# Attention and two MLPs in one kernel: new order of the first loads, alpha transposed on TensorE, value products per head

## The edit

Three things. The loads stand in another order: the constants come before the first value loads, the first windows before the first summaries, the first group's output weights behind the last windows, and keys and values of jobs 5 to 7 are threaded between the later weight groups. Alpha is loaded as 16 rows of 128 and transposed by TensorE into a bank that VectorE copies from. The value product writes, per head, only the 64 rows of its own result, so that all six units of both heads fill one bank densely, and one copy and one subtraction of 128x384 take the place of four each of 64x192.

```diff
     vs_raw0 = place("vs_raw0", [P, BLOCK * D], offset=top)
     y_raw = place("y_raw", [P, 2, KD, CH])
     prelu_alpha = place("prelu_alpha", [P, FT])
+    alpha_rows = place("alpha_rows", [P, P])
     ab = place("ab", [P, 6])
     one_eps = place("one_eps", [P, 1])
     ident = place("ident", [P, P])
...
         def sem(name):
             return ctx.enter_context(nc.semaphore(name))
 
-        consts_loaded = sem("consts_loaded")
+        consts_loaded, alpha_loaded = sem("consts_loaded"), sem("alpha_loaded")
+        pe_alpha, dve_alpha = sem("pe_alpha"), sem("dve_alpha")
 
         k0_loaded = [sem(f"k0_loaded{p}") for p in range(NPAIR)]
         q0_loaded = [sem(f"q0_loaded{p}") for p in range(NPAIR)]
...
                 sp.dma_start(vs_raw[g][0:4 * NB, :],
                              v[g // 2, 4 * (g % 2):4 * (g % 2) + 4].rearrange("h (n j) d -> (h n) (j d)", j=BLOCK)).then_inc(vs_loaded[g], 16)
 
-            def load_w(m, n):
+            def load_w_in(m, n):
 
                 if m:
                     sp.wait_ge(pe_h, LAST + WG * (n + 1))
                 for f in range(WG * n, WG * (n + 1)):
                     sp.dma_start(w_in_raw[:, f, :, :], w_in_v[m][:, f, :, :]).then_inc(w_in_loaded[n], 16)
+
+            def load_w_out(m, n):
+
                 if m:
                     sp.wait_ge(pe_o, LAST + WG * (n + 1))
                 fs = slice(WG * n, WG * (n + 1))
                 sp.dma_start(w_out_raw[:, fs, :], w_out_v[m][:, fs, :]).then_inc(w_out_loaded[n], 16)
 
+            def load_w(m, n):
+                load_w_in(m, n)
+                load_w_out(m, n)
+
             load_first_keys(0)
+            sp.dma_start(alpha_rows[0:FT, :], alpha.rearrange("(f p) -> f p", p=P)).then_inc(alpha_loaded, 16)
             load_first_keys(1)
             load_v_blocks(0)
             load_first_keys(2)
             load_v_blocks(1)
             load_first_keys(3)
+            sp.dma_start(ab[:, 0:4], a_coef.rearrange("(o n) -> o n", o=1).broadcast_to([P, 4])).then_inc(consts_loaded, 16)
+            sp.dma_start(ab[:, 4:6], b_coef.rearrange("(o n) -> o n", o=1).broadcast_to([P, 2])).then_inc(consts_loaded, 16)
             load_first_edges()
+            load_first_windows(0)
             load_first_summaries(0)
-            load_first_windows(0)
             load_first_windows(1)
-            load_w(0, 0)
+            load_w_in(0, 0)
             load_first_windows(2)
             load_first_summaries(1)
             load_first_windows(3)
+            load_w_out(0, 0)
             load_keys(4)
             load_w(0, 1)
-            sp.dma_start(prelu_alpha[:, :], alpha.rearrange("(f p) -> p f", p=P),
-                         allow_slow_non_contiguous=True).then_inc(consts_loaded, 16)
-            sp.dma_start(ab[:, 0:4], a_coef.rearrange("(o n) -> o n", o=1).broadcast_to([P, 4])).then_inc(consts_loaded, 16)
-            sp.dma_start(ab[:, 4:6], b_coef.rearrange("(o n) -> o n", o=1).broadcast_to([P, 2])).then_inc(consts_loaded, 16)
             load_w(0, 2)
+            load_keys(5)
+            load_values(4)
             load_w(0, 3)
-            load_values(4)
             load_w(0, 4)
+            load_w(0, 5)
+            load_values(5)
+            load_w(0, 6)
+            load_keys(6)
+            load_w(0, 7)
             load_v_blocks(2)
-            load_keys(5)
-            load_w(0, 5)
-            load_w(0, 6)
-            load_values(5)
-            load_w(0, 7)
+            load_values(6)
+            load_keys(7)
             load_v_blocks(3)
-            for j in range(NPAIR + 2, JOBS):
+            load_values(7)
+            for j in range(NPAIR + 4, JOBS):
                 load_keys(j)
                 load_values(j)
             for n in range(FT // WG):
...
             for f in range(FT):
                 split_w_in(f)
                 split_w_out(0, f)
-                if f in (5, 11):
-                    summarise_values(2 + f // 8)
+                if f in (11, 15):
+                    summarise_values(2 + f // 15)
 
             for f in range(FT - LW):
                 split_w_out(1, f)
...
                             act.wait_ge(pe_v, 2 * (j - 1) + g + 1)
                         copy(pt[0:KU, g * GU:(g + 1) * GU, :].rearrange("p u c -> p (u c)"), bk[g][0:KU, 0:GU * P]).then_inc(act_pt, 1)
                 elif stage == PV:
-                    for g in range(2):
-                        act.wait_ge(pe_v, 2 * j + g + 1)
-                        if c >= 2:
-                            act.wait_ge(pe_h, (c - 1) * FT)
-                        for h in range(2):
-                            rows = slice(h * QT, (h + 1) * QT)
-                            last = copy(x_hi[rows, c % 2, p, g * GU * QT:(g + 1) * GU * QT].rearrange("p (u r) -> p u r", u=GU),
-                                        bk[g][rows, 0:GU * P].rearrange("p (u r) -> p u r", u=GU)[:, :, rows])
-                        last.then_inc(act_x, 1)
+                    act.wait_ge(pe_v, 2 * (j + 1))
+                    if c >= 2:
+                        act.wait_ge(pe_h, (c - 1) * FT)
+                    copy(x_hi[:, c % 2, p, :], bk[0][:, 0:CH]).then_inc(act_x, 1)
 
             def slot(c, f, n):
 
...
                 if (j, stage) in FIRST_WEIGHTS:
                     weights(0, split)
                     split += 1
-            act.wait_ge(consts_loaded, 48)
+            act.wait_ge(consts_loaded, 32)
             act.activation(ab[:, 4:6], ab[:, 4:6], ACT.Abs).then_inc(act_ab, 1)
             act.wait_ge(act_ab, 1)
 
...
                         dve.tensor_tensor(probs[:, s, us, :], bk[g][:, 0:GU * KU].rearrange("p (u k) -> p u k", u=GU),
                                           prec[:, s, us].unsqueeze(2).broadcast_to([P, GU, KU]), ALU.mult).then_inc(dve_p, 1)
                 elif stage == PV:
-                    for g in range(2):
-                        dve.wait_ge(act_x, 2 * j + g + 1)
-                        for h in range(2):
-                            rows, xs = slice(h * QT, (h + 1) * QT), slice(g * GU * QT, (g + 1) * GU * QT)
-                            last = dve.tensor_tensor(x_lo[rows, chunk(j) % 2, p, xs].rearrange("p (u r) -> p u r", u=GU),
-                                                     bk[g][rows, 0:GU * P].rearrange("p (u r) -> p u r", u=GU)[:, :, rows],
-                                                     x_hi[rows, chunk(j) % 2, p, xs].bitcast(F32).rearrange("p (u r) -> p u r", u=GU),
-                                                     ALU.subtract)
-                        last.then_inc(dve_x, 1)
+                    dve.wait_ge(act_x, j + 1)
+                    dve.tensor_tensor(x_lo[:, chunk(j) % 2, p, :], bk[0][:, 0:CH], x_hi[:, chunk(j) % 2, p, :].bitcast(F32),
+                                      ALU.subtract).then_inc(dve_x, 1)
 
             def slot(c, f, n):
                 for j, stage in stages(c, f, n):
...
 
             for j, stage in FIRST_JOBS:
                 attention(j, stage)
-            dve.wait_ge(consts_loaded, 48)
+                if (j, stage) == (0, KX):
+                    dve.wait_ge(pe_alpha, 1)
+                    dve.tensor_copy(prelu_alpha[:, :], acc[3][:, 0:FT]).then_inc(dve_alpha, 1)
+            dve.wait_ge(dve_alpha, 1)
 
             def g1_low(i):
                 dve.wait_ge(act_g, i + 1)
...
                     if first:
                         pe.wait_ge(k0_loaded[p], 32)
                     else:
-                        pe.wait_ge(dve_x, 2 * before + 1)
+                        pe.wait_ge(dve_x, before + 1)
                         pe.wait_ge(k_loaded, 32 * (j - NPAIR + 1))
                     transposes(bk[0], k_raw, k_raw0, n, 4).then_inc(pe_k, 1)
                     if first:
                         pe.wait_ge(q0_loaded[p], 32)
                     else:
-                        pe.wait_ge(dve_x, 2 * before + 2)
+                        pe.wait_ge(act_pt, 2 * before + 2)
                         pe.wait_ge(q_loaded, 32 * (j - NPAIR + 1))
                     transposes(bk[1], q_raw, q_raw0, P, QTILES).then_inc(pe_q, 1)
                 elif stage == KX and half(j) == 0:
...
                     for g in range(2):
                         pe.wait_ge(act_pt, 2 * j + g + 1)
                         for u in range(g * GU, (g + 1) * GU):
-
-                            values = vw0[0:KU, u, heads(p), :] if first else vw[0:KU, s, u, :, :]
-                            last = pe.matmul(bk[g][:, (u - g * GU) * P:(u - g * GU + 1) * P],
-                                             values.rearrange("p h d -> p (h d)"), pt[0:KU, u, :],
-                                             start=True, stop=True)
+                            for h in range(2):
+                                rows = slice(h * QT, (h + 1) * QT)
+                                values = vw0[0:KU, u, 2 * p + h, :] if first else vw[0:KU, s, u, h, :]
```

(12 more changed lines are left out.)

## The program it belongs to

```python
# q, k, v: (2, 8, 768, 64); w_in: (512, 2048), w_out: (2048, 512), twice; all float32
def _attn_ref(q, k, v):
    block, window = (32, 16)
    k_sum = k.reshape(B, H, nb, block, D).max(axis=3)
    v_sum = v.reshape(B, H, nb, block, D).mean(axis=3)
    scores_l = scale * np.matmul(q, k.transpose(0, 1, 3, 2))
    mask_l = np.abs(pos[:, None] - pos[None, :]) < window
    scores_s = scale * np.einsum('bhsd,bhnd->bhsn', q, k_sum)
    scores_s = scores_s + np.log(block)
    scores_l_m = np.where(mask_l, scores_l, -1000000000.0)
    a = softmax(np.concatenate([scores_l_m, scores_s], axis=-1))
    v_all = np.concatenate([v, v_sum], axis=2)
    return np.matmul(a, v_all)

def _moe_ref(x, w_in, w_out, alpha):
    h = x @ w_in
    g = np.maximum(h, 0.0) + alpha * np.minimum(h, 0.0)
    return g @ w_out

def _moe2_ref(x, w_in, w_out, a, b):
    h = x @ w_in
    P = a[0] + a[1] * h + a[2] * h**2 + a[3] * h**3
    Q = 1.0 + np.abs(b[0]) * np.abs(h) + np.abs(b[1]) * h**2
    return (P / (Q + 1e-06)) @ w_out

x = attn(q, k, v)            # heads side by side: (1536, 512)
out = _moe2_ref(_moe_ref(x))
```

## Where the time went without the edit

| | |
|---|---|
| time, median of 3 (lowest to highest) | 640.69 us (640.65 to 644.03) |
| profiled execution, time and span | 642.14 us, span 640.3 us |
| busy: PE, DVE, ACT, POOL | 616.4 (96%), 429.9 (67%), 330.1 (52%), 197.3 (31%) us |
| PE busy in 0 to 70 us, by tens | 4.0, 8.3, 6.6, 6.2, 8.4, 9.1, 8.1 us |
| PE busy, 70 to 350 us | 280.0 us |
| granted clock, mean | 0.997 |
| read from and written to memory | 32.58 MB, 3.15 MB |

### Its profile

The page is one execution under the profiler, slowest core; times in us unless marked ns, Lnnn a source line. Parts: engine busy times, 40 slices in busy tenths (PEclk is TensorE's granted clock), DMA queues, the critical chain, the costliest instruction groups (busy, mean ns, idle before and its releaser), DMA issues.

```text
span 640.3 us, 9900 instructions
## 1 busy us (share of the span) xinstructions
PE 616.4 (96%) x3504; PEld 585.6 (91%) x3504; DVE 429.9 (67%) x992; ACT 330.1 (52%) x838; POOL 197.3 (31%) x217
## 2 busy tenths in 40 slices
PE   5778999999999999999999999999999999999998
PEld 4768899999999999999999989999999999999996
DVE  3756555656565546565555589877887788887775
ACT  4677544343333433333233287666655676557654
POOL 4544993000000000000132357443344433444331
PEclk9989999999999999999999999999999999999999
DMA  8879951122112220201244410000000010001001
GB/s 169 193 150 271 274 104 24 36 61 62 35 27 49 48 46 6 49 1 31 70 132 132 131 34 1 1 1 34 16 2 0 2 50 1 1 1 50 2 0 50
DMA packets 82209, 37.55 MB, mean 59 GB/s; under 512 B 59760, under 2 KB 76144, under 8 KB 81776
## 3 DMA queue, kind: packets, MB, share of 16 engines
q1 hardware_dynamic: 82160, 36.92, 23.3%
HBM read 32.58 MB, written 3.15 MB: 56 GB/s over the span
## 4 chain that ended last, share of the span: by engine, by line
PE 88%; SPq 9%; DVE 1%; DMA 1%; issue 1%; ACT 0%
PE acc L860 14%; PE acc L858 14%; PE acc L859 14%; PE hid L858 10%; PE hid L860 10%; PE hid L859 10%; PE att L858 4%; PE att L860 4%; PE att L859 3%; SPq L255 3%; PE att L847 2%; PE att L826 2%; PE att L794 1%; PE att L833 1%; SPq L304 1%; DMA q_raw<-in_q_dram 1%
## 5 line engine op out<-in xcount | busy, mean ns | idle before, releaser
L858 PE MATMUL hid<-x_hi,w_in_hi 128*128 128x384 f32 x384 | 130.5, 340 | 2.5 <-DVE g_lo L707 1.8
L859 PE MATMUL hid<-x_lo,w_in_hi 128*128 128x384 f32 x384 | 129.2, 336 | 0.0
L860 PE MATMUL hid<-x_hi,w_in_lo 128*128 128x384 f32 x384 | 129.1, 336 | 0.0
L435 POOL TENSOR_TENSOR w_out_lo<-w_out_raw,w_out_hi 128x512 fp32r<-128x512 f32 x32 | 41.2, 1289 | 247.0 <-ACT w_out_hi L463 246.7
L858 PE MATMUL acc<-g_hi,w_out_hi 128*128 128x384 f32 x256 | 90.6, 354 | 0.0
L453 POOL TENSOR_SCALAR qpart<-habs,ab 128x384 f32<-128x384 f32 x64 | 43.9, 686 | 143.1 <-ACT poly L608 142.5
L860 PE MATMUL acc<-g_hi,w_out_lo 128*128 128x384 f32 x256 | 86.7, 339 | 0.0
L859 PE MATMUL acc<-g_lo,w_out_hi 128*128 128x384 f32 x256 | 86.5, 338 | 0.0
L463 ACT ACTIVATE g_hi<-hid 128x384 fp32r<-128x384 f32 x96 | 48.3, 503 | 62.1 <-PE acc L860 54.5
L707 DVE TENSOR_TENSOR g_lo<-hid,g_hi 128x384 fp32r<-128x384 f32 x64 | 35.5, 555 | 65.8 <-ACT g_hi L463 65.8
L858 PEld LDWEIGHTS hid<-x_hi,w_in_hi 128*128 128x128 f32 x384 | 72.2, 188 | 4.4 <-issue 2.1
(11 more groups left out here) (132 smaller groups left out, 1218.5 us busy)
## 6 DMA issues: line engine op xcount, KB each, us to landing
w_in_raw<-in_moe_w_in_dram SPq DMA_DIRECT2D x32, 256.0 KB, 4.3
w_out_raw<-in_moe_w_out_dram SPq DMA_DIRECT2D x16, 512.0 KB, 4.2
vw<-in_v_dram SPq DMA_DIRECT2D x32, 120.0 KB, 3.2
q_raw<-in_q_dram SPq DMA_DIRECT2D x32, 96.0 KB, 2.9
vs_raw<-in_v_dram SPq DMA_DIRECT2D x4, 768.0 KB, 7.2
out_dram<-out_sb SPq DMA_DIRECT2D x12, 256.0 KB, 2.0
k_raw<-in_k_dram SPq DMA_DIRECT2D x16, 104.0 KB
k_raw<-in_k_dram SPq DMA_DIRECT2D x16, 100.0 KB
```

What stands on the lines that cost most here:

```text
L435: pool.tensor_tensor(w_out_lo[:, f, :], w_out_raw[:, f, :], w_out_hi[f][:, :].bitcast(F32), ALU.subtract).then_inc(pool_w_out, 1)
L858: pe.matmul(dst, lhs[0], rhs[0], start=start, stop=False)
L859: pe.matmul(dst, lhs[0], rhs[1], start=False, stop=False)
L860: return pe.matmul(dst, lhs[1], rhs[0], start=False, stop=stop)
```

## A guess before measuring

It took TensorE's own work as the bound from about 70 us, and chains of transfers and small operations before. Terms 3.3 - 1.7 - 1.0 - 1.9 + 2.6 + 0.1 gave +1.4 us, so 642.0 us, range 637 to 646.5.

## Timing with the edit

Faster: a run takes 0.67% less time than it did.

The changed kernel takes 636.76 us (median of 11 runs, 635.87 to 638.18) against 640.69 us (11 runs, 639.08 to 644.03) before: the ratio is 0.9933, 95% interval 0.9917 to 0.9948. It is faster by 0.5 to 0.8%. The profiled execution took 636.76 us, its span is 635.0 us against 640.3 before; the profiled execution of before, 642.14 us, lies 1.4 us over its median, so differences of the two traces (5.3 us) are somewhat larger than that of the medians (3.9 us).

A forecast was written before the change was run, and what follows sets the result against it.

The forecast's parts named there:

- 0.2 us more a job for the doubled number: Value products, 24 half-width instructions instead of 12: 0.2 us more a job, over twelve saturated jobs and one before, +2.6 us.
- strongest way to the other side: Output weights land by 35 us, half-width products cost nothing: about 4.5 us gained, 636; faster by over 0.5% had 0.26.
- -1.7 us for the splits: Behind pair 3's product, one dense copy and one subtraction replace four of each: about -1.7 us.
- Late output weights: First output weights issued at about 34.5 us instead of 27.8 delay ScalarE's copy and pair 2's value product: +3.3 us.
- Constants and keys: Without the scattered alpha load, constants come in time before the third hidden tile, -1.0 us; job 5's keys too, -1.9 us.
- forecast for the order: New load order: late output weights +3.3 us, constants in time -1.0 us, job 5's keys in time -1.9 us.

## Afterwards

### Why the prediction was wrong

**The outcome.** The kernel became 3.9 us faster (640.7 to 636.8 us) where 1.4 us slower was forecast. The main cause is that the value product became cheaper on TensorE. In the stretch where TensorE is the limit, a job's product took 1.26 us to the next instruction before (12 instructions, 128 stationary and 128 moving columns) and takes 0.85 us after (24 instructions, 64 by 64). Of the 0.41 us, 0.10 go into a longer gap ahead of the first of them (from the start of the instruction before it to its own start: 0.17 us before, 0.27 us after), so 0.31 us stay. Eleven jobs lie between the end of job 4's product (the last job to run ahead of the loop) and the second MLP: 3.4 us. In the two traces that stretch shrank by 5.5 us, from 303.2 to 297.7; the rest is, but for 0.2 us, the 1.9 us in which TensorE no longer waits for the keys and queries of job 5. Ahead of the stretch gains and losses cancel (+0.2 us), and behind it nothing changed. The profiled execution of before was 1.4 us slower than its median, so the traces differ by more (5.3 us) than the medians.

**The step that failed: "0.2 us more a job for the doubled number".** The sum booked the value product, now 24 instructions instead of 12, at +2.6 us for thirteen jobs. It measured -0.31 us a job, -3.4 us over the eleven jobs in the stretch named: a term off by about 6 us, more than the whole distance between 642.0 and 636.8. The step assumed that a float32 product's time goes by moving columns with an allowance for every instruction. Neither held. With 128 stationary columns, halving the moving side changed nothing (105 and 108 ns an instruction; the kernel so cut took 659.8 us). With 64 stationary columns it did: halves in turn, 61 ns with 128 moving columns and 35 ns with 64. What made the product cheap is that both widths are 64 and that neighbours write different halves of the rows (0 to 63, 64 to 127), so use different halves of the array: alternating, 24 instructions took 0.85 us; with the heads in groups 1.01 us, at the same addresses and widths; all in one half 1.54 us, which is more than before the change, and that kernel took 647.1 us. In the changed kernel's trace the instructions start in pairs 6 ns apart, a pair every 58 to 59 ns; all in one half, one starts every 58 to 59 ns. So the halves work side by side. The prediction's strongest way to the other side went no further than that half-width products "cost nothing"; that the product could be cheaper was not considered, though its new destination, rows 0 to 63 and 64 to 127 of one bank, stood in the diff.

The Trainium skill, "TensorEngine Tiling (Array Packing)", section Tiling Modes, lists a mode in which the array is two tiles of 64 columns, and says that different tiles can load weights and multiply in parallel, and that changing the tiling mode drains the engine. The traces agree with the first: 64 ns an instruction in one half against 35 ns alternating is a factor of 1.8. The gap ahead of the products, longer by 0.10 us, fits the second, but no run here shows that it is a drain.

**The fewer copies were not the gain in the loop.** With the narrow products kept but four copies and four subtractions, signalled by half jobs from two banks, the stretch between job 4 and the second MLP was 297.7 us all the same; the kernel took 639.1 us, and the 1.6 us by which its trace is longer than the changed one's lay ahead of the stretch, behind the product of the last of the first four jobs (pair 3): TensorE waits 1.23 us there for a low part of x, and does not in the changed kernel. The forecast had -1.7 us for the splits at that place, which was right. With the four pieces in one bank, made to wait for the whole product, all was lost (642.7 us): there the low parts of x came late, 3.2 us of waits in all. It is the latency of the splits that matters, and only where TensorE waits for them.

**Late output weights: right, slightly too large.** (The first four jobs are called pairs 0 to 3.) The forecast had the first output weights copied by ScalarE at 38.5 us and the value product of pair 2 near 40, +3.3 us. They were copied at 37.6, ScalarE waited 6.51 us for them, and the product started at 38.76, 2.0 us later than before. The product of pair 3 then came 2.8 us later (44.90 us in place of 42.12), with TensorE's granted clock lower in between: 0.50 from 39 to 42 us and 0.55 from 42 to 45, before 0.82 and 1.00. The sum had no term for the clock. With the load put back alone the end of job 4's product came 2.5 us earlier and the kernel took 634.25 us; with the load late but ScalarE's copy of it moved behind pair 3's exponentials it took 635.45 us, as good by the ratio (0.989 and 0.988).

**Constants and keys: right in the changed kernel.** The keys of job 5 were there in time (-1.9 us). TensorE's wait ahead of the MLP's third hidden tile, behind which the constants stood, fell from 1.83 to 0.94 us, by 0.9 where 1.0 was booked. With alpha scattered and the constants late again the kernel with the load put back took 637.7 instead of 634.25 us; in its trace that wait is still 0.94 us, and what is new is one of 3.01 us at 64 us, behind weights whose loads stood behind the scattered one. That the held queue costs is thus shown, that it costs through the constants is not.

**The order as a whole gave nothing.** With the products and splits of before, the new order took 643.0 us against 641.6, a ratio of 0.9997 to 1.0033: what the early constants and keys gave back, the late output weights took. The product with its one copy and one subtraction, in the old order, had the whole gain (638.1 us, ratio 0.992 to 0.996, as the full change's 0.9917 to 0.9948), though 1.4 us of it in the trace is a shorter wait for job 5's keys and queries, and not the product's own time. The forecast for the order, +3.3 - 1.0 - 1.9, +0.4 us, was about right (+0.2 us in the traces, +1.3 in the medians); the term for the product is the one that turned the forecast. The strongest other side, 636 us, came near the measured time by luck: it needed the output weights by 35 us, and they were copied at 37.6; and it had the product cost nothing, where it saved 3.4 us.

Two things stay open. The start varies from kernel to kernel by waits that hand over to each other, so the terms of 1 to 2 us there are not additive to better than about 1 us (with both the load and the copy moved back the kernel took 635.4 us, not less than with the load alone). And why a step follows the larger of the two widths (58 ns at 64 by 64, 109 to 112 ns as soon as either is 128) was not measured by itself: whether 128 stationary columns cost by their load or otherwise stays open.

### What to carry to other kernels

When two small float32 products with 64 stationary columns each are wanted, write them to different halves of the rows and in turn, not as one product of 128 columns half of whose result is thrown away: here 24 narrow instructions cost 0.85 us and the 12 wide ones 1.26, while the same 24 in one half cost 1.54. Before a load is moved back in a queue, look for the first engine that waits for it in program order and for what stands behind that wait; here one copy at 37.6 us, of weights that no product read before 53.6 us, held the probabilities. And when pieces are merged or split, keep the signals as fine as they were, or the test measures the signals.

### What the runs showed of the hardware

A float32 matmul instruction with 128 stationary columns took 105 ns with 128 moving columns and 108 ns with 64 (a job's time over its instructions). With 64 stationary columns and halves in turn it took 61 ns with 128 moving columns and 35 ns with 64, with all in one half 64 ns with 64. By the starts, one instruction held its half for 58 to 59 ns when both widths were 64 and for 109 to 112 ns when either was 128, and instructions to different halves started 6 to 7 ns apart.

A load scattered by element held its queue: the small load of a's constants, issued right behind alpha's 2048 elements, took 4.87 us to issue, and 3.96 us in the kernel with alpha scattered again; in the changed kernel, where it has another place and alpha comes as 16 rows, it took 0.43 us.

The clock fell behind idle time. In the changed kernel TensorE waited 3.31 us ahead of 26.94 us and 4.81 us ahead of 38.76 us, and the granted clock was 0.50 from 29 to 31 us and from 39 to 42 us. The windows of that kernel (busy time and count of each engine, granted clock, DMA share, GB/s):

```profile
20.00:30.00 10.00, 5.99 (x78) 5.37 (x79) 5.89 (x26) 5.54 (x22) 4.64 (x6) 0.88 0.73 159
30.00:40.00 10.00, 5.19 (x42) 4.93 (x42) 2.28 (x14) 3.48 (x12) 2.53 (x2) 0.67 0.85 210
40.00:50.00 10.00, 10.00 (x78) 9.53 (x76) 5.74 (x16) 6.93 (x20) 5.03 (x4) 0.77 0.77 218
```

The granted clock is 0.67 and 0.77 of 2.4 GHz here, a mix of 1.2 and 2.4, where the kernel before had 0.83 and 1.00. The scores at 31.19 us took 2.75 us for 12 instructions, and 1.50 in the kernel before, at 31.45 us and full clock. A busy share of 10.00 in the third window is thus partly slow work: a wait can be paid for a second time behind it.
